# Hashes of a head pair written to four blocks of 32 output partitions, in a fused hash-bucket attention and two MoE layers

## What was changed

The two halves of the columns go to different blocks of 32 partitions of one PSUM bank, instead of to two banks: blocks 0 to 3 hold q left, k left, q right, k right. The tile `bits` becomes 128 partitions by 384 columns instead of 64 by 768. The scaling on ScalarE runs over all 128 partitions, with a factor of 1 for the query rows. Each head's bits are copied by four DMAs of 7 rows by 384 columns instead of two of 7 by 768. The hashes of pair 1 are made in one piece after score tile 4 of head 0, instead of in two pieces after tiles 4 and 5.

```diff
-    c[BAND:BAND + 2 * HASHES, C_BIT] = 2 * PENALTY
-    for a in range(2):
-        c[BAND + HASHES * a + BITS, C_BIT] = -2 * PENALTY * BITS
+    for half in range(2):
+        c[2 * BAND * half:2 * BAND * half + BAND, C_BIT] = 1.0
+        keys = 2 * BAND * half + BAND
+        c[keys:keys + 2 * HASHES, C_BIT] = 2 * PENALTY
+        for a in range(2):
+            c[keys + HASHES * a + BITS, C_BIT] = -2 * PENALTY * BITS
...
-        bits = [sb(f"bits{i}", [2 * BAND, SEQ], F32, at) for i in range(2)]
+        bits = [sb(f"bits{i}", [4 * BAND, HALF], F32, at) for i in range(2)]
...
                 for which, kind in enumerate((QB, KB)):
-                    sp.dma_start(head[b][BIT_ROW:BIT_ROW + HASHES, kind, :],
-                                 bits[i][BAND * which + row:BAND * which + row + HASHES, :]).then_inc(score_in[b], 16)
+                    for half in range(2):
+                        first = BAND * (2 * half + which) + row
+                        sp.dma_start(head[b][BIT_ROW:BIT_ROW + HASHES, kind, half * HALF:(half + 1) * HALF],
+                                     bits[i][first:first + HASHES, :]).then_inc(score_in[b], 16)
...
-            def hash_half(p, half):
-                if half == 0:
-                    pe.wait_ge(pair_loaded[p % 2], 16 * (p // 2 + 1))
-                    if p >= 2:
-                        pe.wait_ge(max_ready, 2 * p - 1)
-                for which in range(2):
-                    o = bank(hash_bank(p) + half)[BAND * which:BAND * (which + 1), 0:HALF]
-                    last = mm(o, proj2[:, :], pair_in[p % 2][:, which, half * HALF:(half + 1) * HALF],
-                              start=True, stop=True)
-                if half == 1:
-                    last.then_inc(hashed, 1)
             def hash_pair(p):
-                hash_half(p, 0)
-                hash_half(p, 1)
+                pe.wait_ge(pair_loaded[p % 2], 16 * (p // 2 + 1))
+                if p >= 2:
+                    pe.wait_ge(max_ready, 2 * p - 1)
+                for half in range(2):
+                    for which in range(2):
+                        band = 2 * half + which
+                        o = bank(hash_bank(p))[BAND * band:BAND * (band + 1), 0:HALF]
+                        last = mm(o, proj2[:, :], pair_in[p % 2][:, which, half * HALF:(half + 1) * HALF],
+                                  start=True, stop=True)
+                last.then_inc(hashed, 1)
...
             for t in range(T):
                 score_tile(0, t)
-                if t >= T - 2:
-                    hash_half(1, t - (T - 2))
+                if t == T - 2:
+                    hash_pair(1)
...
                 act.wait_ge(signs_ready, p + 1)
-                keys = bits[p % 2][BAND:2 * BAND, :]
-                nc.scalar.activation(keys, keys, ACT.Copy, scale=cst[BAND:2 * BAND, C_BIT:C_BIT + 1]).then_inc(bits_ready, 1)
+                rows = bits[p % 2][:, :]
+                nc.scalar.activation(rows, rows, ACT.Copy, scale=cst[:, C_BIT:C_BIT + 1]).then_inc(bits_ready, 1)
...
-                V.tensor_scalar(bits[p % 2][:, :].rearrange("p (a c) -> p a c", a=2), psum[0:2 * BAND, first:first + 2, 0:HALF],
-                                0.0, 0.5, ALU.is_gt, ALU.subtract).then_inc(s_free, 1)
+                V.tensor_scalar(bits[p % 2][:, :], bank(first)[:, 0:HALF], 0.0, 0.5, ALU.is_gt, ALU.subtract).then_inc(s_free, 1)
```

More of the change, by code:

```diff
@@ L573, in _ @@
                 sp.wait_ge(parts_in[h % BUFS], 64 * (h // BUFS + 1))
-                sp.wait_ge(score_in[h % BUFS], 48 * (h // BUFS + 1))
+                sp.wait_ge(score_in[h % BUFS], 80 * (h // BUFS + 1))
             sp.wait_ge(u_ready, NH - 3)
@@ L641, in score_tile @@
                 if t == 0:
-                    pe.wait_ge(score_in[b], 48 * (h // BUFS + 1))
+                    pe.wait_ge(score_in[b], 80 * (h // BUFS + 1))
                     if h:
@@ L1285, in signs @@
                     for h in (2 * p - 4, 2 * p - 3):
-                        dve.wait_ge(score_in[h % BUFS], 48 * (h // BUFS + 1))
+                        dve.wait_ge(score_in[h % BUFS], 80 * (h // BUFS + 1))
                 first = U_BANK if p == 1 else S_BANK + 2 * HASH_PAIR
-                V.tensor_scalar(bits[p % 2][:, :].rearrange("p (a c) -> p a c", a=2), psum[0:2 * BAND, first:first + 2, 0:HALF],
-                                0.0, 0.5, ALU.is_gt, ALU.subtract).then_inc(s_free, 1)
+                V.tensor_scalar(bits[p % 2][:, :], bank(first)[:, 0:HALF], 0.0, 0.5, ALU.is_gt, ALU.subtract).then_inc(s_free, 1)
                 dve.wait_ge(s_free, 1 if p == 0 else tiles_taken(2 * p - 1, 0) - 1)
@@ L1698, in first_split @@
                         pool.wait_ge(parts_in[h % BUFS], 64 * (h // BUFS + 1))
-                        pool.wait_ge(score_in[h % BUFS], 48 * (h // BUFS + 1))
+                        pool.wait_ge(score_in[h % BUFS], 80 * (h // BUFS + 1))
                 whole, high, lower = (half_of(x, 0, 0)[:, j, :] for x in (ring[0][:, :], upper[0][:, :, 1], low[0][:, :]))
```

## The program it belongs to

```python
# 16 heads (2 x 8), seq 768, head_dim 64, proj 64 x 6
q_bits = (einsum('bhsd,dk->bhsk', q, proj) > 0)      # 6 sign bits per row of q and k
k_bits = (einsum('bhsd,dk->bhsk', k, proj) > 0)
q_bucket, k_bucket = sum(q_bits * powers, -1), sum(k_bits * powers, -1)
mask = q_bucket[:, :, :, None] == k_bucket[:, :, None, :]
scores = where(mask, q @ k.T / sqrt(64), -1e9)
attn = softmax(scores)          # rows without a match fall back to uniform
x = (attn @ v) as 1536 tokens x 512
x = moe(x, w_gate, w1, w2)      # top-1 of 8 experts, 512 -> 1024 -> 512
return moe2(x, ...)             # rms norm, gated 512 -> 1536 -> 512
```

## The kernel as it stood

| what | value |
|---|---|
| median time, 3 runs | 702.65 us |
| span of the profiled execution | 700.2 us |
| PE busy | 644.1 us (92%) |
| DVE busy | 408.6 us (58%) |
| ACT busy | 335.4 us (48%) |
| POOL busy | 457.5 us (65%) |
| chain that ended last | PE 72%, DVE 12%, DMA 5% |

### One profiled run, no edit

How to read it: one execution, slowest core, us unless ns; L and a number is a source line. 1 busy time by engine, 2 the same in 40 slices (tenths; PEclk the granted TensorE clock), 3 DMA queues, 4 the chain that set the end, 5 groups by cost and what they waited for, 6 DMA issues and landing times.

```text
span 700.2 us, 15683 instructions
## 1 busy us (share of the span) xinstructions
PE 644.1 (92%) x6547; PEld 445.1 (64%) x6588; DVE 408.6 (58%) x728; ACT 335.4 (48%) x581; POOL 457.5 (65%) x295
## 2 busy tenths in 40 slices
PE   3799999999999558999999989999999999999996
PEld 1256756656667558999999974444444444667773
DVE  6778888898874843544546752144344554544541
ACT  1355555656656135776667864142234333354332
POOL 5378768768789589899989975564337554451113
PEclk9999999999999789999999999999999999999999
DMA  6985676676398059976768990000001000010001
GB/s 176 246 205 115 156 189 125 152 190 132 76 264 330 24 185 224 343 281 240 280 242 279 331 382 34 1 0 1 1 0 61 0 1 1 1 61 2 1 1 60
DMA packets 59430, 94.43 MB, mean 135 GB/s; under 512 B 30208, under 2 KB 34432, under 8 KB 58336
## 3 DMA queue, kind: packets, MB, share of 16 engines
q1 hardware_dynamic: 57440, 87.12, 42.6%
q0 software_dynamic: 1920, 6.31, 2.4%
HBM read 76.98 MB, written 6.30 MB: 119 GB/s over the span
## 4 chain that ended last, share of the span: by engine, by line
PE 72%; DVE 12%; DMA 5%; POOL 3%; issue 3%; ACT 3%; SPq 1%; POOLq 0%; DVEq 0%; ACTq 0%
PE psum L920 6%; PE psum L921 6%; PE psum L919 6%; PE psum L987 5%; PE psum L988 4%; PE psum L986 4%; PE psum L651 3%; PE psum L867 3%; PE psum L866 3%; PE psum L865 3%; PE psum L845 3%; PE psum L847 2%; PE psum L846 2%; PE psum L931 2%; PE psum L930 2%
## 5 line engine op out<-in xcount | busy, mean ns | idle before, releaser
L1667 POOL TENSOR_TENSOR probs_lo<-probs 128x768 bf16<-128x768 f32 x80 | 119.4, 1500 | 58.3 <-ACT probs L1076 57.9
L1689 POOL TENSOR_TENSOR low<-ring 128x2048 bf16<-128x2048 f32 x39 | 139.1, 3602 | 8.7 <-DMA ring<-in_moe_w 8.6
L1076 ACT ACTIVATE probs<-psum 128x384 f32<-128x384 f32 x192 | 92.6, 490 | 72.6 <-PE psum L666 70.0
L1788 POOL TENSOR_TENSOR s_lo<-gv,s_hi 128x512 bf16<-128x512 f32 x36 | 47.0, 1306 | 119.9 <-ACT s_hi L1038 119.9
L1319 DVE TENSOR_REDUCE psum<-psum 128x1 f32<-128x768 f32 x96 | 88.3, 960 | 15.5 <-PE psum L651 15.0
L920 PE MATMUL psum<-y,ring 128*128 128x512 bf16 x189 | 71.6, 379 | 0.3
L921 PE MATMUL psum<-y,low 128*128 128x512 bf16 x189 | 71.6, 379 | 0.2
L865 PE MATMUL psum<-hT,ring 128*128 128x0 bf16 x320 | 67.8, 235 | 4.3 <-POOL low L1689 1.8
L919 PE MATMUL psum<-y,ring 128*128 128x512 bf16 x187 | 70.8, 379 | 0.2
L1514 DVE SCALAR_TENSOR_TENSOR hT<-psum,hT 128x512 bf16<-128x512 f32 x80 | 53.5, 689 | 25.3 <-ACT hT L1104 24.2
L867 PE MATMUL psum<-hT,low 128*128 128x0 bf16 x320 | 67.8, 235 | 0.0
(11 more groups left out here) (249 smaller groups left out, 1767.2 us busy)
## 6 DMA issues: line engine op xcount, KB each, us to landing
ring<-in_moe_w SPq DMA_DIRECT2D x20, 2048.0 KB, 8.9
pair_in<-in_qk SPq DMA_DIRECT2D x8, 1152.0 KB, 5.4
head<-in_qk SPq DMA_DIRECT2D x16, 384.0 KB
head<-in_qk SPq DMA_DIRECT2D x32, 192.0 KB, 5.5
head<-pair_in SPq DMA_DIRECT2D x32, 192.0 KB, 3.6
value<-in_v SPq DMA_DIRECT2D x16, 192.0 KB, 6.4
ring<-in_moe_w_gate SPq DMA_DIRECT2D x4, 768.0 KB, 10.0
ring<-in_moe_w_val SPq DMA_DIRECT2D x4, 768.0 KB, 11.1
```

What stands on the lines that cost most here:

```text
L1076: nc.scalar.activation(probs[h % 2][:, t, half * HALF:(half + 1) * HALF], bank(ST_BANK + n % 2)[:, 0:HALF], ACT.Exp, scale=SCALE).then_inc ...
L1667: G.tensor_tensor(probs_lo[par][:, t, :], probs[par][:, t, :], probs_up[par][:, t, :], ALU.subtract)\
L1689: G.tensor_tensor(half_of(lower, k, side), half_of(whole, k, side), half_of(high, k, side), ALU.subtract)\
```

## Expected

Attention was taken to alternate between TensorE and VectorE, each pair's saving limited by the hash. Six pairs save 3.6 us, the start costs 0.4 us: -3.2 us, so 699.4 us, range 697.0 to 702.4 us.

## On the chip

Change in run time: -0.62%.

The changed kernel takes 698.55 us (median of 4 runs, 697.57 to 700.41) against 703.43 us (701.92 to 704.56) before: ratio 0.9938, 95% interval 0.9918 to 0.9958. A second measurement of the same two kernels gave 0.994 (0.992 to 0.996). The profiled execution spans 697.3 us against 700.2 us.

What follows compares the result with a forecast made beforehand.

Steps and rivals of the forecast that it cites:

- Four blocks run at once: Hash on TensorE: with four different output blocks, four records run at once, about 0.8 us instead of 1.44 us, 0.65 us less.
- The step from the full-width float32 matmul: Hash on TensorE: 0.48 us per 512-column record gives about 0.36 us for 384; eight need 2.9 us serially but take 1.44 us.
- A pair saves 0.6 us, limited by the hash and not by the sum of hash and signs: Attention, six pairs: each saves about 0.6 us, 3.6 us together; VectorE's wait behind GpSimd moves forward with the hash.
- The start loses 0.4 us in all: Kernel start: extra DMA issues for pair 1's bits cost 0.4 us net against before, swallowing the early gain.
- Hash 0 would lose 1.3 us: Kernel start: hash 0, 2.79 us before, becomes about 1.3 us shorter; signs and scaling 0.45 us each.
- For pair 0 this nets a gain of 0.6 us: Kernel start: shorter hash 0, signs and scaling, against two more DMA issues of 0.79 us per head, net 0.6 us gained.
- For pair 1, whose bits TensorE awaits: Kernel start: the extra issues for pair 1's bits make TensorE wait, costing 0.4 us in all and swallowing the early gain.
- the prediction's own sum: Whole kernel: 3.6 us saved by six pairs, less 0.4 us lost at the start, makes 3.2 us less.
- The strongest way to the other side: Whole kernel: hashes still two at once, start losing 1.5 and 0.6 us, pairs returning only 0.23 us each: 703.4 us.

## Review

### Why the prediction was right in its direction and its time, and where its steps for the start missed

The forecast was 699.4 us, 3.2 us less than before, by a shorter hash in six pairs minus a small loss at the start. The kernel takes 698.55 us, with a ratio of 0.9938 (0.9918 to 0.9958), so about 4.4 us less.

**The main cause is the shorter hash on TensorE, and it repeats for each pair.** The hash takes 0.79 us instead of 1.41 us up to the next matmul, and the distance from one pair's signs to the next falls from 26.01 to 25.40 us (26.02 to 25.38 us in second profiles). Over the five distances that is 3.1 us. With each hash made twice, and so as long as before, but everything else as changed, the distance went back to 25.85 us and the time to that of the kernel before (ratio 1.0011, 0.9984 to 1.0037). The time went back by more than these distances account for, which stays open.

**Four blocks run at once: right.** Before, eight float32 records of 384 columns on two blocks of output partitions took 1.48 us with their tail; on four blocks they take 0.85 us, and sixteen of them, two rounds of four blocks, 1.50 us. The step from the full-width float32 matmul, about 0.36 us for each record of 384 columns, to two at a time and then four at a time was sound. The Trainium skill, "TensorE: Matmul & The Clock Gate", section "Part 3: Packing small matmuls — row/col tiling", says that matmuls whose outputs lie in different 32-partition blocks of PSUM run concurrently in the array; the trace agrees, with 1.41 us for two blocks at a time and 0.79 us for four.

**A pair saves 0.6 us, limited by the hash and not by the sum of hash and signs: right, and the reason too.** The signs became 0.39 us shorter (0.95 to 0.56 us), but they ended in a wait. VectorE's low part of the values, behind them, needs 0.96 us alone; it took 2.13 us before and 1.98 us after at pair 2, ending 0.8 us behind GpSimd's low part of the exponentials each time. That one starts when TensorE has left the hash. With the signs stretched to 0.89 us the operation shrank to 1.65 us and the distance stayed at 25.38 us. The Trainium skill, "GPSIMD Engine Reference", section "1. Specifications", says that GpSimd shares its SBUF interfaces with VectorE and contends with operations that have two SBUF inputs; the low part is one, and the trace agrees with 1.98 us against 0.96 us.

**The start loses 0.4 us in all: missed.** The first score tile after pair 2's hash that waits for VectorE, a wait point whose place already contains one pair's gain of 0.6 us, came 2.05 us later in one pair of profiles (54.62 against 52.57 us), and 0.16 us later in another (53.69 against 53.53 us). With the gain added back that is a loss of 0.8 to 2.7 us. Four steps failed:

- "Hash 0 would lose 1.3 us" was true of TensorE (2.77 to 1.51 us) and brought nothing. VectorE had waited only 0.52 us for this hash, so no more than that could reach the signs. And GpSimd, whose low part of the keys waits for the same hash, now began it at 8.53 instead of 9.66 us, beside VectorE's preparation of the router weights. There a cast took 1.48 instead of 0.20 us, and ended with GpSimd's operation. So the signs of pair 0 started at 10.22 instead of 9.61 us. In all six profiles with the short hash this cast, or a copy just ahead of it (0.18 us before), took 1.34 to 1.49 us. The rows, kernel before (VectorE, then GpSimd), then changed kernel:

```profile
8.63 0.20 DVE L1278 CAST router_hi<-router 128x64 bf16<-128x64 f32 x1
9.61 0.95 DVE L1288 TENSOR_SCALAR bits<-psum 64x768 f32<-64x768 f32 x1 [0.52 <-PE psum L629]
...
9.66 1.47 POOL L1652 TENSOR_TENSOR pair_in<-pair_in 128x768 bf16<-128x768 f32 x1 [1.32 <-PE psum L629]
```

```profile
8.56 1.48 DVE L1279 CAST router_hi<-router 128x64 bf16<-128x64 f32 x1
...
8.53 1.46 POOL L1652 TENSOR_TENSOR pair_in<-pair_in 128x768 bf16<-128x768 f32 x1 [0.27 <-POOL value L1646]
```

- "For pair 0 this nets a gain of 0.6 us" became a loss of 1.35 us: the load of pair 1 went out at 16.08 instead of 14.73 us (16.41 instead of 14.98 us in second profiles). The two extra issues were priced nearly right, 1.46 us against 2 x 0.79 us; signs and scaling together gave 0.72 us, and what was missing is the gain of hash 0, in whose place stand the 0.61 us of later signs. With two of four copies per head moved to ScalarE for pair 0 alone, the load went out at 14.71 us and the hash of pair 1 began at 20.86 us, against 22.66 and 22.40 us. The load itself needs 5.95 to 7.24 us from its issue to the start of this hash, from profile to profile; that is why the loss looks large in one pair of profiles and small in the other.
- "For pair 1, whose bits TensorE awaits", the wait was to swallow the early gain. It was 0.37 us in one profile of the kernel before and absent in the other, and in the two of the changed kernel no matmul waits for these bits (a weight load does, by 0.26 and 0.28 us). What held TensorE was the start of the hash of pair 1 and then the clock. With that hash in halves and the clock up early, the wait came up: 1.35 us at the weight load.
- The clock was not thought of. The kernel before made the hash of pair 1 in two parts around a score tile and ran at 2.4 GHz by the score blocks at 26.7 us. With the hash in one shorter piece TensorE idled 1.73 us for the maxima, and the 170 ns spacing came at 33.2 us (31.4 us in the second profile). From the start of this hash to the wait point the changed kernel needs 31.96 and 31.29 us against 31.31 and 31.27 us, though one pair's 0.6 us should be gone: a loss of 0.6 to 1.3 us. With the hash in halves again the 170 ns spacing was there at 28.3 us and the stretch took 30.27 us.

**Why the time still came out near.** At the cast of the positions, after attention, the changed kernel led by 0.95 us in the first pair of profiles and by 3.0 us in the second, 2.0 us on average: the six pairs' 3.7 us less a start loss of 1.7 us. By the prediction's own sum, with the start as measured, the kernel would have become about 2 us faster and not 3.2 us. The ratio says 3.0 to 5.8 us (2.8 to 5.6 us in the second measurement). So that the time fell within 0.9 us of the forecast is partly luck: the start was put too low, and something else made up for it.

The longer form of the scatter, 17.8 instead of 15.6 us, stood in the first profile of the kernel before and not in that of the changed one and makes 2.2 us of their difference; a second profile of the kernel before had the shorter form, so it is no effect of the change. Spans differ by 2.9 and 2.4 us. Why the timed runs differ by more than the profiled ones is open. Their mean granted clock differs: it was 0.970 to 0.978 in 20 of the 66 runs of the kernel before for which it is on record, and never below 0.980 in 56 runs of the changed kernel and its edited forms. Among runs at 0.984 to 0.986 the median is 702.1 us before (27 runs) and 699.9 us changed (4 runs), 2.2 us apart and near the spans. No run changes the clock alone, so this shows no cause. Also open is why the kernel with the copies moved and the one with the hash of pair 1 in halves, both ahead at the start, have no better ratio (0.9942 and 0.9965). In their one profile each, the stretch behind the positions, where nothing was edited, took 463.0 and 462.3 us against 459.8 and 461.4 us in the changed kernel, with the longer scatter, 2.2 us, in both; whether the longer scatter turns up more often with one of them was not counted.

The strongest way to the other side, hashes still two at a time with 703.4 us, did not occur. Its loss at the start, 2.1 us, was closer in size than the sum's 0.4 us, but not for its reason: the whole hash of pair 1 holds up the last score tile no longer than its first half did before (1.45 against 1.42 us).

### What to carry to other kernels

Small float32 products whose outputs need 32 partitions or fewer, like these of 128 rows by 32, are worth spreading over all four blocks of output partitions, and the wider tile then shortens the element-wise work behind it. Before counting both gains, ask whether the second ends in a wait: here the operation behind the signs ended 0.8 us after GpSimd's, whenever it began, so shorter signs ahead of it were worth nothing as long as GpSimd had begun first. At the start of a kernel, count DMA issues ahead of the first large loads one by one, look at what each engine did before it waited for the work that becomes shorter, and look at what a shorter matmul leaves of TensorE's idle time there.

### What the runs showed of the hardware that was not expected

- VectorE and GpSimd operations on SBUF that overlap can stretch either one: VectorE's low part of the values from 0.96 to 1.98 us where GpSimd was first, GpSimd's low part of the exponentials from 1.47 to 2.06 us where VectorE was first, and a cast of 64 columns on VectorE, which has one input, from 0.20 to 1.48 us.
- Two blocks at a time and four at a time take the same time for each step: 1.50 us for sixteen records on four blocks and 1.48 us for eight on two.
- The first of twelve scatter issues on GpSimd takes either 1.20 or 3.90 us while VectorE makes its one-hot tiles (4.85 us), in the same kernel from one execution to the next.
- The granted clock in the profile reads 1.00 in stretches where score blocks of 384 columns follow each other at 320 ns, and in those where they do at 170 ns.
